# Splitting g in its own step in a fused attention and mixture-of-experts kernel

### What is the reference?

```python
# attention over keys and values averaged in groups of 8
scores = scale * q @ k_p.T;  attn = softmax(scores);  attn_out = attn @ v_p     # B=8, H=8, S=576, D=64
x = attn_out as (4608, 512)
# dense part
a = x @ w1;  b = x @ w2                     # 512 -> 1024 each
x = (a * b @ w3) @ w_out                    # 1024 -> 1024 -> 512
# routed part, 8 experts
logits = x @ w_gate + modality_bias[modality_id]
e = argmax(logits);  gate = softmax(logits)[e]
out = gate * (relu(x @ e_w1[e]) @ e_w2[e])  # 512 -> 1024 -> 512
```

### Which lines change?

The two products of a step get semaphores of their own: w1 (a) is run whole before w2 (b), except in a stage's first step, and ScalarE copies a on the first semaphore. Both halves of g are made at the end of their own step instead of in the next one. The second pair of one-hots moves from step 5 to 6 and its tables from step 6 to 7. The attention scores and softmax parts of the first stage move to other steps. The first 256 expert rows are turned behind the sixth half of the last stage's second product, not the eighth.

```diff
@@ -79,13 +79,13 @@
 
 
 QT = S // 4
-FIRST_SCORE = {1: 0, 3: 1, 4: 2, 5: 3, 6: 4}
+FIRST_SCORE = {0: 0, 1: 1, 2: 2, 4: 3, 5: 4}
 LATER_SCORE = {0: 2, 2: 3, 4: 4}
-FIRST_PART = {1: [(0, 0)], 2: [(1, 0), (2, 0)], 3: [(0, 1)], 4: [(1, 1), (2, 1), (0, 2)], 5: [(1, 2), (2, 2), (0, 3)],
-              6: [(1, 3), (2, 3), (0, 4)], 7: [(1, 4), (2, 4)]}
+FIRST_PART = {0: [(0, 0)], 1: [(1, 0), (2, 0), (0, 1)], 2: [(1, 1), (2, 1), (0, 2)], 3: [(1, 2), (2, 2)],
+              4: [(0, 3)], 5: [(1, 3), (2, 3), (0, 4)], 6: [(1, 4), (2, 4)]}
 LATER_PART = {0: [(0, 2)], 1: [(1, 2), (2, 2)], 2: [(0, 3)], 3: [(1, 3), (2, 3)], 4: [(0, 4)], 5: [(1, 4), (2, 4)]}
-ONEHOT_AT = {4: (0, 1), 5: (2, 3)}
-TABLE_AT = {5: (0, 1), 6: (2, 3)}
+ONEHOT_AT = {4: (0, 1), 6: (2, 3)}
+TABLE_AT = {5: (0, 1), 7: (2, 3)}
 ROUND_AT = (0, Q, 2 * Q, 3 * Q, QT - Q)
 
 
@@ -319,6 +319,7 @@
         w12h_ready = sem("w12h_ready")
         w12l_ready = sem("w12l_ready")
         w12l_late = sem("w12l_late")
+        a_done = sem("a_done")
         ab_done = sem("ab_done")
         a_copied = sem("a_copied")
         g_ready = sem("g_ready")
@@ -807,14 +808,30 @@
                     x_split(8 * b + 6 if b < B else 8 * b + KC // 2)
                 if j > 1:
                     pe.wait_ge(g_ready, J * b + j - 1)
-                for cs in (range(0, 2), range(2, 4)):
-                    if j == 0 and cs[0]:
-                        x_split(8 * (b + 1) if b < B else 8 * b + KC)
-                    for n, (wh, wl) in enumerate(((w1h, w1l), (w2h, w2l))):
-                        for c in cs:
-                            mm = split(bank[:, n, :], wh[:, c, fs], wl[:, c, fs], xh[:, c, :], xl[:, c, :],
-                                       c == 0, c == KC - 1)
-                mm.then_inc(ab_done, 1)
+
+                def a_part(cs):
+                    for c in cs:
+                        mm = split(bank[:, 0, :], w1h[:, c, fs], w1l[:, c, fs], xh[:, c, :], xl[:, c, :],
+                                   c == 0, c == KC - 1)
+                    if c == KC - 1:
+                        mm.then_inc(a_done, 1)
+
+                def b_part(cs):
+                    for c in cs:
+                        mm = split(bank[:, 1, :], w2h[:, c, fs], w2l[:, c, fs], xh[:, c, :], xl[:, c, :],
+                                   c == 0, c == KC - 1)
+                    if c == KC - 1:
+                        mm.then_inc(ab_done, 1)
+
+                if j == 0:
+                    a_part(range(0, 2))
+                    b_part(range(0, 2))
+                    x_split(8 * (b + 1) if b < B else 8 * b + KC)
+                    a_part(range(2, KC))
+                    b_part(range(2, KC))
+                else:
+                    a_part(range(KC))
+                    b_part(range(KC))
 
             def mul_x2(b, g, part):
                 t, col = G * b + g, P * g
@@ -862,7 +879,7 @@
                     if b + 2 < B and n in (1, 4):
                         may_score(b + 2, n // 4)
                         score(n // 4)
-                    if b == B and n == 7:
+                    if b == B and n == 5:
                         turn_x(0, 0, 1)
 
             def products(b, rounds):
@@ -1025,7 +1042,7 @@
                     act.activation(xh[:, c, :], x_tail[:, c, :], ACT.Copy).then_inc(xh_ready, 1)
 
             def copy_a(b, j):
-                act.wait_ge(ab_done, J * b + j + 1)
+                act.wait_ge(a_done, J * b + j + 1)
                 if b or j > 1:
                     act.wait_ge(gl_ready, J * b + j - 1)
                 act.activation(ac[:, j % 2, :], ab[j % 2][:, 0, :], ACT.Copy).then_inc(a_copied, 1)
@@ -1086,22 +1103,20 @@
                         hi_x(b + 1, n // 2)
                     if b + 2 < B and n in (1, 4):
                         exp_p(b + 2, n // 4)
+                    if b == B and n == 5:
+                        hi_xt(0)
                     if b == B and n % 2:
                         hi_piece(1, n // 2)
-                    if b == B and n == 7:
-                        hi_xt(0)
 
             def products(b, parts):
                 for j in range(J):
                     copy_a(b, j)
-                    if j:
-                        hi_g(b, j - 1)
                     if b and j == 1:
                         exp_gate(b - 1)
                     for part, m in parts.get(j, ()):
                         if part == 1:
                             exp_p(b + 1, m)
-                hi_g(b, J - 1)
+                    hi_g(b, j)
 
             def hi_piece(runs, c):
 
@@ -1213,6 +1228,7 @@
 
             def mul_ab(b, j):
                 dve.wait_ge(a_copied, J * b + j + 1)
+                dve.wait_ge(ab_done, J * b + j + 1)
                 if b or j > 1:
                     dve.wait_ge(gh_ready, J * b + j - 1)
                     dve.wait_ge(gl_ready, J * b + j - 1)
@@ -1397,6 +1413,7 @@
                     soft_max(b + 2, 1)
                 take_logits(b, 2)
                 if b == B:
+                    lo_xt(0, 0, 1, None)
                     lo_piece(1, 2)
                 if att:
                     soft_sum(b + 2, 1)
@@ -1405,13 +1422,10 @@
                     take_logits(b, 3)
                 else:
                     lo_piece(1, 3)
-                    lo_xt(0, 0, 1, None)
 
             def products(b, parts):
                 for j in range(J):
                     mul_ab(b, j)
-                    if j:
-                        lo_g(b, j - 1)
                     if b and j == 0:
                         route_pick(b - 1)
                     for part, m in parts.get(j, ()):
@@ -1424,13 +1438,13 @@
                         route_onehot(b - 1, g)
                     if j == 6:
                         route_bias(b)
+                    if b == B and j == 3:
+                        first_expert()
                     if b and j == 7:
                         route_add(b - 1)
-                    if b == B and j == 3:
-                        first_expert()
+                    lo_g(b, j)
                     if b == B and j == 7:
                         first_rows()
-                lo_g(b, J - 1)
 
             def lo_piece(runs, c):
```

### What does the profiler show before the change?

One profiled execution on the slowest core, in us unless ns is written; L12 is line 12 of the kernel. 1 busy time (PEld: TensorE's weight loads), 2 busy tenths in 40 slices (PEclk: granted clock), 3 DMA queues, 4 the chain that ended last, 5 costly groups with the idle time before them and its releaser, 6 DMA issues.

```text
span 1261.3 us, 25945 instructions
## 1 busy us (share of the span) xinstructions
PE 1204.1 (95%) x10806; PEld 1056.4 (84%) x10807; DVE 521.8 (41%) x1159; ACT 258.3 (20%) x518; POOL 210.9 (17%) x246
## 2 busy tenths in 40 slices
PE   7999999998999989989999999899999999999996
PEld 5877887987878879778888888889999989989995
DVE  0836656365473653644613223452222233222221
ACT  1322212222222112222221212311111122111111
POOL 2550221021220210212000000021212112112121
PEclk9999999998999989989999999999999999999998
DMA  9540232130230321302100003124111111111111
GB/s 364 201 147 16 97 93 87 56 124 27 81 107 19 99 80 57 118 32 81 28 27 9 18 17 121 64 68 176 59 33 48 52 33 41 44 42 58 33 42 43
DMA packets 41246, 92.76 MB, mean 74 GB/s; under 512 B 9411, under 2 KB 16707, under 8 KB 40132
## 3 DMA queue, kind: packets, MB, share of 16 engines
q1 hardware_dynamic: 32308, 66.68, 15.8%
q0 software_dynamic: 6400, 20.50, 5.2%
q10 hardware_dynamic: 2448, 4.26, 1.0%
HBM read 70.93 MB, written 21.01 MB: 73 GB/s over the span
## 4 chain that ended last, share of the span: by engine, by line
PE 92%; DVE 4%; ACT 1%; DMA 1%; issue 1%; SPq 0%; POOL 0%; DVEq 0%; POOLq 0%
PE ab L709 16%; PE ab L710 16%; PE ab L711 15%; PE x2p L709 6%; PE rt L709 6%; PE x2p L710 6%; PE x2p L711 6%; PE rt L710 5%; PE rt L711 5%; PE sct L773 3%; PE ab L795 2%; PE ab L722 2%; PE sct L852 1%; PE rt L722 1%; PE x2p L722 1%; DMA wo_t<-in_w_out_t 1%
## 5 line engine op out<-in xcount | busy, mean ns | idle before, releaser
L709 PE MATMUL ab<-xth,e1h 128*128 128x256 f32 x608 | 170.4, 280 | 7.0 <-issue 5.0
L710 PE MATMUL ab<-xtl,e1h 128*128 128x256 f32 x608 | 171.3, 282 | 0.0
L711 PE MATMUL ab<-xth,e1l 128*128 128x256 f32 x608 | 169.9, 279 | 0.0
L1219 DVE TENSOR_TENSOR ac<-ab,ac 128x512 f32<-128x512 f32 x72 | 49.7, 690 | 193.7 <-ACT ac L1031 190.7
L709 PEld LDWEIGHTS ab<-xth,e1h 128*128 128x128 f32 x608 | 114.9, 189 | 8.1 <-issue 5.2
L1554 DVE SCALAR_TENSOR_TENSOR htl<-ab,hth 128x512 fp32r<-128x512 f32 x76 | 52.3, 691 | 160.2 <-ACT hth L1122 160.1
L709 PE MATMUL ab<-xh,w1h 128*128 128x512 f32 x288 | 117.0, 406 | 1.5 <-DVE xl L1203 1.5
L1031 ACT ACTIVATE ac<-ab 128x512 f32<-128x512 f32 x72 | 43.1, 598 | 359.9 <-PE ab L711 359.9
L710 PEld LDWEIGHTS ab<-xtl,e1h 128*128 128x128 f32 x608 | 115.1, 189 | 0.7
L711 PEld LDWEIGHTS ab<-xth,e1l 128*128 128x128 f32 x608 | 114.9, 189 | 0.0
L1122 ACT ACTIVATE hth<-ab 128x512 fp32r<-128x512 f32 x76 | 45.5, 598 | 335.1 <-PE ab L711 335.1
(11 more groups left out here) (198 smaller groups left out, 2417.4 us busy)
## 6 DMA issues: line engine op xcount, KB each, us to landing
kv<-in_v SPq DMA_DIRECT2D x24, 512.0 KB, 4.7
qt<-in_q SPq DMA_DIRECT2D x8, 1280.0 KB, 5.9
kv<-in_k SPq DMA_DIRECT2D x16, 576.0 KB, 7.7
x_rows<-xr SPq DMA_DIRECT2D x36, 256.0 KB, 3.2
stage<-in_moe_w SPq DMA_DIRECT2D x8, 1024.0 KB, 10.7
vp<-v_rows SPq DMA_DIRECT2D x32, 192.0 KB, 3.4
w3b<-in_moe_w ACTq DMA_DIRECT2D x16, 256.0 KB, 6.6
wo_x<-in_moe_w_out SPq DMA_DIRECT2D x8, 256.0 KB, 7.1
```

The lines of the kernel that those rows point to most:

```text
L709: pe.matmul(outp, lh, rh, start=first, stop=False)
L710: pe.matmul(outp, lh, rl, start=False, stop=False)
L711: return pe.matmul(outp, ll, rh, start=False, stop=last)
L1219: dve.tensor_tensor(ac[:, j % 2, :], ab[j % 2][:, 1, :], ac[:, j % 2, :], ALU.mult).then_inc(g_ready, 1)
```

### What were the times without the change?

| what | before |
|---|---|
| median of 3 runs | 1267.4 us (1264.92 to 1269.45) |
| profiled execution, time / span | 1263.13 / 1261.3 us |
| TensorE (PE) busy | 1204.1 us, 95% |
| VectorE (DVE) busy | 521.8 us, 41% |
| ScalarE (ACT) busy | 258.3 us, 20% |
| GpSimd (POOL) busy | 210.9 us, 17% |
| mean granted TensorE clock | 0.983 |
| chain that ended last | PE 92%, DVE 4%, ACT 1%, DMA 1%, issue 1% |

### What was predicted before the run?

TensorE, busy 95% of the span, was taken as the bound. Waits for g 20.2 x 0.97, one-hots 9 and expert rows 2 make 30.6 us off the median of 1267.4: 1237 us, range 1230 to 1250.

### What happened to the run time?

Run time went down by 4.5%.

| | before | after |
|---|---|---|
| median, four runs each | 1267.86 us | 1209.87 us |
| lowest to highest | 1264.92 to 1269.45 | 1209.18 to 1211.08 |
| profiled execution, time / span | 1263.13 / 1261.3 us | 1209.18 / 1207.3 us |
| TensorE (PE) busy / not busy | 1204.1 / 57.2 us | 1183.3 / 24.0 us |
| mean granted TensorE clock | 0.983 | 0.995 |

The ratio is 0.9546 (95% interval 0.9526 to 0.9566): 58.0 us less, and 27 us less than predicted. The spans of the two profiled executions differ by 54.0 us. Of these 33.2 us are time in which TensorE is not busy, and 20.8 us are busy time, though the number of matmuls is the same (10806).

What follows compares the result with a forecast made beforehand.

Steps and rivals of the forecast that it cites:

- as matmul count and shapes stay: End of the sum: 20.2 x 0.97 + 9 + 2 = 30.6 us off, with matmul count and shapes unchanged.
- refilling the matmul pipeline: At TensorE's waits: they cost somewhat more than they show, the reason for the range's low end of 1230 us.
- The waits ahead of the second product: TensorE's waits for the split of g, 17.3 us in eight and 2.9 us in two: 20.2 x 0.97 gained.
- no longer stands in this path: Splitting of g before the second product: the copy of a is out of that path; no size of its own.
- the eighth piece: Last piece of g in a stage: ready after some 2.1 us, covered by 21 matmuls of at least 2.1 us.
- The waits for the one-hots: TensorE's ten waits before the one-hot tables, 10.4 us: a later step for the one-hots takes away 9 us.
- the last stage's share: Part of the 10.4 us of one-hot waits that was to stay, 9 us being taken as gone.
- The turn of the first expert rows: Before the first expert rows: turning them two halves earlier hides TensorE's one wait of 2.1 us.
- The way to the other side: VectorE's fuller steps hold the next bank 0.5 us in each of 72 steps, 36 us: 1272 us; slower 0.03.

### Why was the prediction wrong?

The direction and the mechanism were right, and the gain was 58.0 us where 30.6 were predicted. The main cause of the gain is that TensorE stands still 33.2 us less, in the profiled executions, and that with the stops the stretches of half clock behind them have gone too, 15 to 16 us.

- **The step that failed: the sum counted only the length of the waits.** It ended "as matmul count and shapes stay", which took TensorE's busy time as fixed. It fell by 20.8 us with the same 10806 matmuls. The granted clock was 0.983 before and 0.995 after; it dropped to its lower level, 1.2 GHz of 2.4, for 3.41 us eleven times before and once after. The same 120 matmuls took 6.28 us with such a drop and 4.75 without, those of a product step 7.09 and 5.47, so ten drops are 15 to 16 us. The prediction left 7 us of its range for "refilling the matmul pipeline", none in the sum; that part is real but smaller, 0.24 us behind a stop of 2.16 us and 3 to 5 us in all by estimate. For the clock it had no term, although the profile gave 0.983, which over 1261 us is up to 21 us lost. What brings the drop was tried on the changed kernel. A stop of some 2.1 us put back in each of nine stages (in the first 2.97 us for 1.05) cost 28.3 us (1238.2 against 1209.9), of which the waits are 18.9, and the drops rose from 1 to 7; with the same stop filled with 16 matmuls whose results nobody uses, the kernel took 1231.9 us and had 2 drops. The Trainium skill agrees, in its page "TensorE: Matmul & The Clock Gate", section "Part 1: The HAM clock gate": the array's clock is set by how busy TensorE has been recently.
- **The waits ahead of the second product** were predicted to lose 19.6 us (97% of 20.2) and lost 19.1. Here the reading was right. Splitting g in its own step alone left 7.9 us of such waits and gained 27.0 us, the early copy alone gained 17.6 us, both together 36.9 us and left 2.6 us of waits; the copy, which the prediction only said "no longer stands in this path", is what covers the eighth piece (whose three parts, 0.69, 0.62 and 0.69 us, are 2.0 us and not the 2.1 it wrote).
- **The waits for the one-hots** were predicted to lose 9 of 10.4 us, with the last stage's share staying. All 10.4 went. With one-hots and tables moved alone on the kernel before, the time fell by 26.1 us, some 9.5 us of it by six drops of the clock less; in the changed kernel, with g already early, undoing them cost 8.2 us.
- **The turn of the first expert rows** was priced at 2.1 us, by a wait for xtl that belongs to the second expert tile and stayed at 2.1 us. The turn acted on another wait, 5.0 us that the profile put down to "issue", a name for a wait whose releaser it does not show. The turned rows stood behind 1.90 us of ScalarE and 2.29 us of VectorE work on the last piece of expert weights. Moved alone, the turn took 7.3 us off; put back in the changed kernel it cost 6.3.
- **The first stage's moves** were given nothing. With them undone the changed kernel took 1214.5 us, against 1209.9 and 1212.4 unaltered on other chips, and its wait for g in that stage was 2.9 us for 1.1.
- **The way to the other side,** that fuller steps of VectorE would hold each bank by 0.5 us (1237 and 36 us, which are 1273 and not 1272), did not come: no wait of TensorE for a free bank shows, and in the stage looked at VectorE was free 1.25 us before step 7's product.

By the profiled executions the sum would have been: g 19.1, one-hots 10.4, turn 5.0, loads at the start 0.6, clock 15 to 16, together 50 to 51 of the 54.0 us; the rest fits the 3 to 5 us of restarts. The other 4 us of the 58.0 lie between the profiled execution of the kernel before (1263.1) and its median (1267.9), and they are clock as well: in 39 more executions of the kernel before, from 1260.8 us at a clock of 0.984 to 1274.0 at 0.974, span times clock stayed between 1237 and 1242 us. The number of drops in one execution is not fixed by the program, and the profiled one had fewer than most.

### What carries over to other kernels?

Where TensorE is over 90% busy, a wait of 2 us ahead of it costs its length, some 0.2 us of restart and, after about half of such stops here, 1.5 to 1.6 us of half clock behind it: look at the granted clock right behind each stop before pricing its removal, and take what the mean clock lacks to 1, times the span, as the most that the clock can give back. One profiled execution counts these drops for itself alone; the clocks of the other executions tell whether it is a usual one. Gains by the clock do not add up: the one-hots were worth 26.1 us with all other waits present and 8.2 us with them gone. A wait that the profile puts down to "issue" has a cause all the same; read the other engines' timelines up to its end before choosing another row.

### What did the hardware show unexpectedly?

Computing more was faster: 144 matmuls of no use, run where the kernel before stood still, took 11.1 us off it (1260.8 us against 1271.9, with a median clock of 0.988 against 0.975).

All stretches of half clock between the opening phase and the end, 55 in the sixteen traces, each 3.41 us long or twice that, begin in a stop of TensorE of 1.2 us or more or within 2.1 us behind it; the shortest was 1.21 us, with one of 0.42 us close behind, in the kernel with g split in its own step and a copied early. Of 111 stops of 1.4 us or more 53 had one, and 58, of 2.16 us among others, had none. In repeated executions of the changed kernel the same 2.1 us wait on xtl had such a stretch behind it once and none the other time.

VectorE's one-hot of 128x288 took 0.42 us alone and 1.05 us while GpSimd's additions ran; it then ended 0.17 us behind an addition. In the kernel before, the two instructions ahead of the 2.42 us wait took 2.01 us from start to end, where an undisturbed pair took 0.62, which is part of why the one-hots came late. The Trainium skill says in its page "SBUF — State Buffer", section "SBUF: two separate sides", that VectorE, in a mode that uses both its ports or with two SBUF inputs, and GpSimd take turns on a shared pair of ports, one blocking the other for a whole instruction. The durations agree with that, but no run here shows which mode the one-hot runs in, and none took GpSimd's work away.
